# Softmax statistics of a two-resolution attention: the pooled maximum written to SBUF, and the small constant of the divisor added as an immediate

## What was changed

Row 0 of `stat` no longer holds 1e-9. The reduction over the pooled scores writes its three maxima there instead of into spare columns of the scores' PSUM bank, and the scaling reads them from there. The divisor's first step is a `tensor_scalar` that adds 1e-9 as an immediate to the sums of row 2, where before a `tensor_reduce` added rows 0 and 2. The memset of row 0 at the start and the wait before it are gone.

```diff
             dve.memset(stat[:], 1.0).then_inc(dve_order, 1)
-            dve.wait_ge(dve_order, 1)
-            dve.memset(stat[:, :, 0, :], 1e-9).then_inc(dve_order, 1)
...
             def max_pooled(n, u):
                 i = n * CH + u
                 dve.wait_ge(dscores_ready, i + 1)
-                dve.tensor_reduce(ps_sd[0:2 * QD, NM * SD:NM * SD + NM],
+                dve.tensor_reduce(stat[0:2 * QD, u % 2, 0, NT:NT + NM],
                                   ps_sd[0:2 * QD, 0:NM * SD].rearrange("p (m w) -> p m w", w=SD),
                                   AX_X, ALU.max).then_inc(max_ready, 1)
                 dve.wait_ge(max_ready, i + 1)
-                dve.tensor_scalar(stat[0:2 * QD, u % 2, 1, NT:NT + NM], ps_sd[0:2 * QD, NM * SD:NM * SD + NM],
+                dve.tensor_scalar(stat[0:2 * QD, u % 2, 1, NT:NT + NM], stat[0:2 * QD, u % 2, 0, NT:NT + NM],
                                   -SCALE / POOL ** 2, None, ALU.mult).then_inc(negmax_ready, 1)
 
             def divisors(n, u, rows, a, z, done):
 
                 x = stat[0:rows, u % 2, 3, a:z]
-                sums = stat[0:rows, u % 2, 0:3:2, a:z].rearrange("p k t -> p t k")
-                dve.tensor_reduce(x, sums, AX_X, ALU.add).then_inc(recip_ready, 1)
+                dve.tensor_scalar(x, stat[0:rows, u % 2, 2, a:z], 1e-9, None, ALU.add).then_inc(recip_ready, 1)
...
-            dve.wait_ge(dve_order, 2)
+            dve.wait_ge(dve_order, 1)
             pool_k(0, 0)
```

## What the kernel has to compute

```python
def sm_attn(qq, kk, vv):
    s = scale * np.matmul(qq, kk.transpose(0, 1, 3, 2))
    s = s - np.max(s, axis=-1, keepdims=True)
    a = np.exp(s)
    a = a / (np.sum(a, axis=-1, keepdims=True) + 1e-09)
    return np.matmul(a, vv)
out_d = sm_attn(q_d, k_d, v_d)          # pooled: 144 x 144 per head
out_up = np.repeat(out_d, factor, axis=2)
...
attn = np.exp(scores - np.max(scores, axis=-1, keepdims=True))   # band
attn = attn / (np.sum(attn, axis=-1, keepdims=True) + 1e-09)
return out_up + np.matmul(attn, v)
...
x = np.where(h > 0.0, h, np.exp(np.minimum(h, 0.0)) - 1.0) @ w_out    # h = x @ w_in
x = (s * np.maximum(h, 0.0) ** 2 + b) @ w_out                        # second layer
```

## Where the time went without the edit

| | |
|---|---|
| the profiled execution's own time | 931.45 us |
| its span in the trace | 929.6 us |
| TensorE busy | 904.8 us (97%) |
| VectorE busy | 400.2 us (43%) |
| ScalarE busy | 412.5 us (44%) |
| GpSimd busy | 155.4 us (17%) |

### Its profile

How to read it: one execution, slowest core, us unless ns; L and a number is a source line. 1 busy time by engine, 2 the same in 40 slices (tenths; PEclk the granted TensorE clock), 3 DMA queues, 4 the chain that set the end, 5 groups by cost and what they waited for, 6 DMA issues and landing times.

```text
span 929.6 us, 16146 instructions
## 1 busy us (share of the span) xinstructions
PE 904.8 (97%) x5936; PEld 852.3 (92%) x5936; DVE 400.2 (43%) x774; ACT 412.5 (44%) x1104; POOL 155.4 (17%) x148
## 2 busy tenths in 40 slices
PE   6988899999999999999999999999999999999997
PEld 5777799999999999999999989999998999999896
DVE  5999934233233233232233443443443443443433
ACT  7999966444344343344466432232232332322222
POOL 6678546300000000000156400000000000000000
PEclk8999979999999999999999999999999999999999
DMA  8888534100000000000044200000000000000000
GB/s 188 210 204 209 116 105 135 56 1 1 1 0 0 0 0 0 0 1 1 23 126 124 69 1 0 35 1 1 35 0 0 34 0 0 35 1 1 34 1 35
DMA packets 42929, 41.47 MB, mean 45 GB/s; under 512 B 3616, under 2 KB 30080, under 8 KB 42880
## 3 DMA queue, kind: packets, MB, share of 16 engines
q1 hardware_dynamic: 42880, 40.83, 16.8%
HBM read 36.09 MB, written 4.72 MB: 44 GB/s over the span
## 4 chain that ended last, share of the span: by engine, by line
PE 89%; DVE 4%; issue 3%; ACT 3%; DMA 0%; DVEq 0%; SPq 0%; ACTq 0%
PE ps_h L513 43%; PE ps_y L534 22%; PE ps_y L532 22%; ACT prob L564 1%; DVE prob L696 1%; DVE xy L780 1%; DVE ps_sd L709 1%; PE ps_t L446 1%; PE ps_s L422 1%; PE ps_x L466 1%; DVE kd L689 1%; DVE stat L722 0%; DMA qbd<-in_qt 0%; PE ps_xd L475 0%; DVE stat L720 0%
## 5 line engine op out<-in xcount | busy, mean ns | idle before, releaser
L656 ACT ACTIVATE g_hi<-tmp 128x384 fp32r<-128x384 f32 x192 | 101.0, 526 | 262.6 <-PE ps_y L534 153.1
L800 DVE TENSOR_TENSOR g_lo<-tmp,g_hi 128x384 fp32r<-128x384 f32 x192 | 107.4, 559 | 205.5 <-ACT g_hi L656 205.5
L650 ACT ACTIVATE tmp<-ps_h 128x384 f32<-128x384 f32 x192 | 94.2, 491 | 229.0 <-PE ps_h L513 224.7
L513 PE MATMUL ps_h<-xs_hi,win_late_lo 128*128 128x384 f32 x576 | 193.8, 336 | 0.0
L513 PE MATMUL ps_h<-xs_hi,win_late_hi 128*128 128x384 f32 x576 | 193.8, 336 | 0.0
L513 PE MATMUL ps_h<-xs_lo,win_late_hi 128*128 128x384 f32 x576 | 193.6, 336 | 0.0
L792 DVE SCALAR_TENSOR_TENSOR tmp<-tmp,ps_h 128x384 f32<-128x384 f32 x96 | 53.2, 554 | 163.6 <-ACT tmp L653 162.7
L513 PEld LDWEIGHTS ps_h<-xs_lo,win_late_hi 128*128 128x128 f32 x576 | 108.3, 188 | 3.3
L513 PEld LDWEIGHTS ps_h<-xs_hi,win_late_hi 128*128 128x128 f32 x576 | 108.2, 188 | 3.2
L513 PEld LDWEIGHTS ps_h<-xs_hi,win_late_lo 128*128 128x128 f32 x576 | 108.3, 188 | 0.0
L796 DVE TENSOR_TENSOR tmp<-tmp 128x384 f32<-128x384 f32 x96 | 55.2, 575 | 121.0 <-ACT tmp L650 121.0
(11 more groups left out here) (87 smaller groups left out, 1443.5 us busy)
## 6 DMA issues: line engine op xcount, KB each, us to landing
wstage<-in_w_in SPq DMA_DIRECT2D x32, 256.0 KB, 2.8
wstage<-in_w_out SPq DMA_DIRECT2D x32, 256.0 KB, 2.8
kall<-in_kt SPq DMA_DIRECT2D x16, 288.0 KB, 4.2
qbd<-in_qt SPq DMA_DIRECT2D x32, 144.0 KB, 4.2
v<-in_v SPq DMA_DIRECT2D x16, 288.0 KB
out<-wstage SPq DMA_DIRECT2D x18, 256.0 KB, 2.2
vwin<-in_v SPq DMA_DIRECT2D x16, 224.0 KB
vwin<-in_v SPq DMA_DIRECT2D x32, 32.0 KB
```

Source lines behind the costliest of these rows:

```text
L513: mm = pe.matmul(o, w_chunk(0, a, j)[:, c * P:(c + 1) * P], xs[x][:, slot, c, :], start=(c == 0 and p == 0), stop=(c == CH - 1 and p == 2))
L650: act.activation(x, ps_h[:, j % 4, 0:TB], ACT.Relu, scale=-1.0 if layer == 0 else 1.0).then_inc(relu_ready, 1)
L656: act.activation(g[0][:, j % 2, :], x, ACT.Copy).then_inc(hi_ready, 1)
L800: dve.tensor_tensor(g[1][:, j % 2, :], x, g[0][:, j % 2, :].bitcast(F32), ALU.subtract).then_inc(g_ready, 1)
```

## A guess before measuring

The prediction took VectorE to bound the attention stage, with ScalarE close behind; savings of 26 ns a pair, 0.4 us over 16 pairs, and one memset less led to 929.1 us, range 927.4 to 930.7, mostly from shifted GpSimd meetings.

## Measured

The edit cost 1.6% of the run time.

The changed kernel took 943.71 us (median of 4 runs, 942.14 to 945.20) against 930.05 us for the kernel before (4 runs, 929.37 to 931.45). The ratio is 1.0156, with a 95% interval from 1.0130 to 1.0184: slower by about 14 us, where no change was forecast. Over all 21 recorded runs of the changed kernel the median is 944.80 us. The ratios in this document are estimated from the single runs without one slow run (942.79 us, of the changed kernel with GpSimd's work cut), and need not equal the quotient of the two medians beside them.

The account below looks back on a forecast made before the run.

Parts of the forecast that it names:

- VectorE is the fullest engine, and what the stage loses passes into the end: Attention stage: VectorE busy 86.80 of 90.00 us, ScalarE 85.81; the feed-forward layers start when attention ends.
- The sum of savings: Three small VectorE operations per pair of heads: 26 ns a pair less, 0.4 us over 16 pairs.
- 9 ns shorter: Scaling of the pooled maximum: 157 ns with input in PSUM against 148 ns for a small operation in SBUF.
- 13 and 4 ns from fewer inputs: Divisor's first step: 9 and 3 fewer inputs at 1.5 ns an element save 13 and 4 ns.
- a gain of 2.8 us: Faster by over 2.8 us would need 175 ns a pair, three small operations at almost a third; chance 0.12.
- The new small operations were taken not to wait for GpSimd: Attention's new add and scaling: the sum of 26 ns a pair includes no wait for GpSimd.
- the waits as a rival: New add and SBUF scaling wait for GpSimd like the pooled normalisation; little weight within 0.07 for slower by over 0.3%.
- every way to slower: Whole kernel: slower by over 0.3%, chance 0.07; its strongest way was new operations waiting for GpSimd.
- The rival's size: Add and scaling waiting for GpSimd: 0.45 us more a pair, 7 us over 16 pairs, 936.7 us; given little weight.

## Review

### Why the prediction was wrong

**The main cause.** The change cost 1.56% (interval 1.30 to 1.84), about 14 us, because its small operations wait for GpSimd. A `tensor_scalar` whose input and output both lie in SBUF and that starts while a GpSimd operation runs does not end before it: of the 48 such operations that the change brings, 29 met one and ended 0.02 to 0.03 us after it, lasting up to 1.24 us; the other 19 took 0.15 to 0.17 us. The three places of the code that the change touches (the scaling of the pooled maximum, and the first step of the divisor, once for the band and once for the pooled part) took 25.8 us in total against 7.5 us before. VectorE bounds the stage (86.80 of 90.00 us busy before), so the attention ended 11.9 us later and the layers started that much later. With the divisor's add alone in the kernel before the time rose by 1.23% (interval 0.87 to 1.59, 940.99 against 928.74 us); with a `tensor_reduce` over the same 9 or 3 elements, to the same place, in its stead the ratio was 1.0017 (0.9982 to 1.0052), and that operation took at most 164 ns. With GpSimd's pooling of q and v cut to a few elements none of the 48 took over 196 ns.

The Trainium skill's page "SBUF — State Buffer" (section "Who interferes with whom") says that `copy`, `cast` and `tensor_scalar` can take the pair of SBUF ports that VectorE shares with GpSimd, that whoever comes second blocks fully, and that `tensor_reduce` never contends on trn2. For `tensor_scalar` and `tensor_reduce` this case's traces agree: durations up to 1.24 us with ends 0.02 to 0.03 us behind GpSimd's, and 141 to 176 ns for every small reduction; no copy or cast was looked at. The Trainium skill's page "VectorE: DVE Perf Modes" (section "What auto-detection actually checks") asks, for the mode that uses the second port, for a source and a destination in SBUF with outermost sizes that are both even or equal; the counts here are 9 and 3, odd and equal, and these operations did wait. So a small or odd size was no protection.

**VectorE is the fullest engine, and what the stage loses passes into the end: right.** VectorE had 16.6 us more busy time up to the start of the layers (10.82 + 86.80 + 5.63 = 103.25 us before, 12.87 + 87.16 + 19.85 = 119.88 us after). 11.9 us of them moved that start. The other 4.7 us filled time in which VectorE had been idle.

**The sum of savings, 26 ns for each of the 16 pairs of heads: wrong in sign even without the waits.** The prediction expected a small operation from SBUF to be 9 ns shorter than one from PSUM (it set a `tensor_scalar` against a `tensor_reduce`), and 13 and 4 ns from fewer inputs. Where nothing is waited for, the scaling took 165 ns from SBUF and 157 from PSUM, the add 165 and 158 ns where the reductions had taken 166 and 148. Only the pooled maximum's reduction became shorter, 592 instead of 599 ns. That is 8 - 1 + 10 - 7, about 10 ns a pair more, not less. It is too little to matter beside the waits. The prediction also said that a gain of 2.8 us, 175 ns a pair, would need the three small operations at almost a third of their time; they took 471 ns together, so 63% of their time would have done.

**The new small operations were taken not to wait for GpSimd: the step that failed.** The prediction put the waits of the three small operations at nothing in its sum; they came to 18.3 us of VectorE's time. It had the waits as a rival: it saw that the pooled normalisation ended 0.47 us after a GpSimd operation, and asked whether the new operations would stand still in the same way. It gave every way to slower 7% together, and set this one aside because reductions and reciprocals on one SBUF input do not wait. That is true of those kinds (reductions 141 to 176 ns, reciprocals 170 to 218 ns in all kernels) but says nothing of a `tensor_scalar`: which kind of operation it is decides, along with where its operands lie. The one small `tensor_scalar` in that part of the kernel before read PSUM, so no row of that trace could clear the new ones, and two of the three replaced exactly a kind that is immune.

**The rival's size was also too low: 7 us, 936.7 us.** It took one wait a pair at the normalisation's mean of 0.45 us. There are three places, with means of 0.54, 0.34 and 0.27 us above the operations that they replace, 1.14 us a pair and 18.3 us over 16 pairs. Little of it came back behind them: the two normalisations together took 32.5 us after and 33.5 before.

**Where the halves stand.** The divisor's add alone costs 1.23%, the pooled maximum in SBUF alone, and with it its scaling, 0.37% (interval 0.16 to 0.58, by the medians 0.21%: 930.70 against 928.74 us); the sum is 1.60%, the whole 1.56%. With the pooled maximum alone the scalings took 5.6 us more (8.1 against 2.5), of which the two normalisations gave 1.3 back (32.2 against 33.5). The add got nothing back: with it alone its 32 executions took 15.0 us more than the reductions (20.0 against 5.0), and the normalisations 0.9 us more than before (34.4 us).

**What stays open.** With GpSimd's pooling cut to slivers, so that the small operations hardly waited for it, the changed kernel still had a median 3.8 us above the unchanged one with the same cut (930.08 and 926.24 us), at a standard deviation of 2 to 3 us in the runs of each. In the traces of that pair, 4.9 us apart, one wait of ScalarE for a weight load (3.0 against 0.3 us) and the lower clock at the start of the layers (1.7 us) make up nearly all of it; whether the change brings them about was not tested. The full change's attention also ran at a lower granted clock (0.91 from 20 to 110 us, 1.00 before), in stretches that follow gaps of TensorE: it was busy for 2.36 us from 95 to 100 us, and the clock from 100 to 105 us was 0.71. What this adds beside the waits of VectorE was not separated. And single traces scatter: with the `tensor_reduce` in the add's place the layers started at 119.08 us, 2.6 us earlier than in the trace of the kernel before, though no wait was taken away, so the 11.9 us are good to a few us.

### What to carry to other kernels

Before an instruction on VectorE is exchanged for a "cheaper" one while GpSimd is busy, ask of which kind the new one is and where its operands lie: here a `tensor_scalar` with input and output in SBUF cost up to 1.24 us on three elements, and a `tensor_reduce` on the same elements, or the same `tensor_scalar` reading PSUM, 0.14 to 0.17 us. A wait seen on one kind of operation can't be ruled out for another by the calm of a third; look for a row of the same kind with the same operand memories. If minimum and maximum of a group differ eightfold, set the ends of the long ones beside the ends of the other engine's instructions.

### What the runs showed of the hardware

- The wait ends with the running GpSimd operation, not with a queue of them: an add at 73.52 us ended 0.03 us after GpSimd's operation ended at 74.56, although the next one began at 74.51. One exception among the 29: a scaling that began at 30.77 us, 0.03 us before one GpSimd operation ended, ended 0.02 us after the next, at 31.93 us. So the price of one meeting is about the rest of one GpSimd operation.
- The memory of the input decides for the scaling: on three elements it took 156 to 158 ns in all its 16 executions from PSUM, and 165 to 1159 ns from SBUF in the changed kernel.
- A scaling of three elements is not shorter from SBUF than from PSUM where it waits for nothing: 165 and 157 ns.
- Taking GpSimd's work away gave the kernel before only 0.33% (interval 0.06 to 0.60), though VectorE's normalisations took 7.3 us less: ScalarE was then busy for 30.00 of 30.00 us from 80 to 110 us.
